# Attention on TensorE: six products of the identity ahead of each half level, and a block ring of two banks

**Profiler page.** How to read it: one execution, slowest core, us unless ns; L and a number is a source line. 1 busy time by engine, 2 the same in 40 slices (tenths; PEclk the granted TensorE clock), 3 DMA queues, 4 the chain that set the end, 5 groups by cost and what they waited for, 6 DMA issues and landing times.

```text
span 2867.9 us, 49961 instructions
## 1 busy us (share of the span) xinstructions
PE 2446.5 (85%) x22049; PEld 2162.9 (75%) x22049; DVE 1626.0 (57%) x2498; ACT 897.5 (31%) x1421; POOL 249.2 (9%) x196
## 2 busy tenths in 40 slices
PE   1365556555659999999999999999999999999999
PEld 1354445444558888869999999989999998999998
DVE  7888988898649888855334333333333333333333
ACT  2243224322249999941111111111111112111111
POOL 0000000000006666620000000000000000000000
PEclk8565667576669999999999999999999999999999
DMA  1002210211141000010000000000000000000001
GB/s 50 29 35 60 60 27 35 81 60 27 38 160 45 1 1 1 1 44 23 23 1 23 23 14 9 23 23 1 23 23 23 1 23 23 1 23 23 1 12 56
DMA packets 62279, 82.02 MB, mean 29 GB/s; under 512 B 27504, under 2 KB 44144, under 8 KB 62064
## 3 DMA queue, kind: packets, MB, share of 16 engines
q1 hardware_dynamic: 62064, 78.83, 8.5%
HBM read 64.67 MB, written 14.16 MB: 27 GB/s over the span
## 4 chain that ended last, share of the span: by engine, by line
PE 72%; DVE 5%; ACT 2%; issue 2%; DMA 1%; POOL 0%; SPq 0%; ACTq 0%; DVEq 0%
PE bank L795 23%; PE bank L797 23%; PE bank L796 23%; DVE KQ L423 1%; DVE W L423 1%; PE bank L392 1%; PE bank L356 1%; PE bank L369 1%; ACT AT L612 1%; DVE entry L423 1%; PE bank L308 0%; DVE QK L423 0%; DVE blk L552 0%; DMA Wg<-in_moe_w_gate 0%; POOL gl L931 0%
## 5 line engine op out<-in xcount | busy, mean ns | idle before, releaser
L1161 ACT ACTIVATE Hh<-bank 128x512 fp32r<-128x512 f32 x384 | 230.4, 600 | 1309.2 <-PE bank L797 1309.2
L1109 DVE SCALAR_TENSOR_TENSOR Hl<-bank,Hh 128x512 fp32r<-128x512 f32 x384 | 265.6, 692 | 522.5 <-ACT Hh L1161 522.0
L795 PE MATMUL bank<-W2h,Hh 128*128 128x384 f32 x1536 | 514.3, 335 | 0.0
L797 PE MATMUL bank<-W2h,Hl 128*128 128x384 f32 x1536 | 514.1, 335 | 0.0
L796 PE MATMUL bank<-W2l,Hh 128*128 128x384 f32 x1536 | 513.7, 334 | 0.0
L1125 DVE SCALAR_TENSOR_TENSOR acc<-bank,Pw,acc 128x384 f32<-128x384 f32 x336 | 207.5, 618 | 412.7 <-PE bank L797 411.9
L797 PE MATMUL bank<-x_rest,W1l 128*128 128x512 f32 x960 | 374.8, 390 | 0.0
L796 PE MATMUL bank<-x_rest,W1h 128*128 128x512 f32 x960 | 374.6, 390 | 0.0
L795 PE MATMUL bank<-x_rest,W1h 128*128 128x512 f32 x960 | 373.8, 389 | 0.0
L795 PEld LDWEIGHTS bank<-W2h,Hh 128*128 128x128 f32 x1536 | 288.4, 188 | 3.1
L796 PEld LDWEIGHTS bank<-W2l,Hh 128*128 128x128 f32 x1536 | 288.4, 188 | 3.1
(11 more groups left out here) (165 smaller groups left out, 3565.8 us busy)
## 6 DMA issues: line engine op xcount, KB each, us to landing
entry<-in_moe_w SPq DMA_DIRECT2D x32, 768.0 KB, 5.4
x_rest<-x_store SPq DMA_DIRECT2D x10, 768.0 KB, 7.7
entry<-in_a_re SPq DMA_DIRECT2D x8, 576.0 KB, 3.9
entry<-in_a_im SPq DMA_DIRECT2D x8, 576.0 KB, 6.1
entry<-in_q SPq DMA_DIRECT2D x8, 576.0 KB, 6.3
K<-in_k SPq DMA_DIRECT2D x8, 576.0 KB, 7.5
Vs<-in_v SPq DMA_DIRECT2D x8, 576.0 KB, 6.4
x_store<-yh SPq DMA_DIRECT2D x16, 288.0 KB, 3.4
```

The lines of the kernel that those rows point to most:

```text
L795: pe.matmul(out, ah, bh, start=first, stop=False)
L797: return pe.matmul(out, al, bh, start=False, stop=last)
L1109: ve.scalar_tensor_tensor(out=Hl[hb][:, f, :], in0=bank[f][:, :], scalar=0.0, in1=Hh[hb][:, f, :].bitcast(F32), op0=ALU.max, op1=ALU.subtr ...
L1161: ac.activation(Hh[hb][:, f, :], bank[f][:, :], ACT.Relu).then_inc(A.sem, A.tick("hidden_high", u, n, f))
```

**Starting point.**

| what | value |
|---|---|
| time, median of 3 runs | 2864.07 us |
| profiled execution, time / span | 2869.19 us / 2867.9 us |
| mean granted TensorE clock over the span | 0.897 |
| TensorE busy, whole span | 2446.5 us (85%) |
| VectorE busy, whole span | 1626.0 us (57%) |
| TensorE busy, of 100 us, 200 to 300 / 900 to 1000 us | 57.38 / 98.83 us |
| VectorE busy, of 100 us, 200 to 300 / 900 to 1000 us | 86.78 / 89.33 us |
| granted clock, 200 to 300 / 900 to 1000 us | 0.64 / 1.00 |

**Computes.**

```python
for t in range(S):
    ar, ai = (a_re_n[:, :, t, :, None], a_im_n[:, :, t, :, None])
    new_re = ar * S_re - ai * S_im
    new_im = ar * S_im + ai * S_re
    kv = np.einsum('bhd,bhe->bhde', k[:, :, t], v[:, :, t])
    S_re, S_im = (new_re + kv, new_im)
    y[:, :, t] = np.einsum('bhd,bhde->bhe', q[:, :, t], S_re)
...
x = _moe_ref(x=x, **moe_kwargs)
return _moe2_ref(x=x, **moe2_kwargs)
```

**Modification.** Ahead of each of the 12 half levels of a unit TensorE multiplies the identity with itself six times, 128 by 128, into bank 2. Nothing reads the result. The blocks' ring has the two banks 0 and 1, so that each block waits for the reader of the block two before it, where it was three.

```diff
         def block_bank(u, nb):
-            return bank[(u * N_BLOCKS + nb) % 3]
+            return bank[(u * N_BLOCKS + nb) % 2]
 
         def wait_block_bank(u, nb):
 
-            if nb >= 3 and nb - 3 < len(LEVELS) * 2:
-                pe.wait_ge(V.sem, V.at("blk", u, nb - 3))
-            elif nb >= 3:
-                pe.wait_ge(A.sem, A.at("off_diagonal", u, nb - 3))
+            if nb >= 2 and nb - 2 < len(LEVELS) * 2:
+                pe.wait_ge(V.sem, V.at("blk", u, nb - 2))
+            elif nb >= 2:
+                pe.wait_ge(A.sem, A.at("off_diagonal", u, nb - 2))
             elif u:
-                pe.wait_ge(A.sem, A.at("off_diagonal", u - 1, N_BLOCKS + nb - 3))
+                pe.wait_ge(A.sem, A.at("off_diagonal", u - 1, N_BLOCKS + nb - 2))
...
         def tensor_attention():
+            def keep_busy():
+
+                for _ in range(6):
+                    pe.matmul(bank[2][:, 0:P], ident[:, :], ident[:, :], start=True, stop=True)
+
...
                 for li, size, half in small_blocks():
+                    keep_busy()
                     if li:
                         pe.wait_ge(V.sem, V.at("scaled", u, half, li - 1))
                     wait_block_bank(u, nb)
```

**After the run.** The edit cost 1.5% of the run time.

The kernel took 2909.93 us (median of four runs, 2904.49 to 2916.11) against 2865.51 us before (the three runs given above and a fourth): a ratio of 1.0152, with a 95% interval from 1.0138 to 1.0166. That is some 44 us more. The profiled executions differ by 36.2 us in span (2904.1 against 2867.9 us).

A forecast was written before the change was run, and what follows sets the result against it. VectorE was taken to set the pace, except in the VectorE-TensorE chain at each unit's head. Half levels two to four at +0.9, -0.5, -0.5 us and the ring's 0.9 made +0.8 us a unit, 7 over eight: 2871 us, range 2845 to 2910.

The forecast's parts named there:

- a case thought unlikely: At a unit's head, with TensorE's clock staying low: three times 2.8 us exposed, some 65 us over eight units.
- Later in a unit they lie in TensorE's idle time: After a unit's head, the added products fill time in which TensorE is idle; only about three at the start lie on the chain.
- The price of six products: Ahead of each half level on TensorE: 2.8 us at the low clock, 1.4 us at the full one, as estimates.
- close enough gaps for the full clock there: At a unit's head, six products per half level bring the full clock: half level's products 1.51 to 1.03 us, state products 2.80 to 1.4.
- gave the fourth half level -0.5 us: Fourth half level of a unit: products +1.4 us, state products ahead -1.4, its own products -0.5, so -0.5 us.
- the 6.1 us of waits: VectorE's waits for the blocks at a unit's first three updates, taken as the most the clock can give back there.
- The second was forecast at +0.9 us: Second half level of a unit: added products +1.4 us, its own products at the full clock -0.5 us.
- the third at -0.5: Third half level of a unit, with state products ahead: +1.4 - 1.4 - 0.5 = -0.5 us.
- The ring of two: At a unit's end, products must wait for the first of the copies: some 0.9 us on the path to the next unit.

**Why the prediction was right in its direction and wrong in its size.**

The main cause of the slower kernel: the products ahead of the fourth and fifth half level of each unit stand in the chain from VectorE's update to TensorE and back, and they run at half the clock, 2.89 us a set. Without these two sets the kernel took 2875.3 us, with all of them 2909.9 (before: 2865.5). With TensorE kept at work in the idle waits just ahead of them, so that the clock stayed at 1.00, all sets together took 2879.5 us. Where the two sets were left out, the clock fell to 0.50 all the same; so most of the loss needs both, the products in this place and the low clock.

- **The direction, the range and the place.** The forecast was 2871 us, slightly slower, through products that lie on the chain at the head of a unit: some 7 us of loss, where 44 were measured. The range ended at 2910 us, and 2909.93 lies inside it by 0.07 us: the range held only because it was stretched to cover most of a case thought unlikely, and that it reached just far enough is luck. The place was right: the first five half levels alone gave 2904.4 us, the other seven alone 2873.3, both with the ring of two. "Later in a unit they lie in TensorE's idle time" held, but for the last unit.
- **The price of six products.** The forecast was 2.8 us at the low clock and 1.4 at the full one; the trace shows 2.7 to 2.9 and 1.5 to 1.6. It was right by luck, through two errors that cancel: an instruction of 128 columns was put at 0.47 us by the columns, where it takes some 0.23 at the low clock (2.8 / 12), and a product was taken for one instruction, where it is two.
- **The step that failed.** The prediction had the products "close enough gaps for the full clock there", and gave the fourth half level -0.5 us. The clock did reach 1.00, and held it through the second and third half level; the third's wait fell from 0.68 to 0.36 us. But the gap that lets it fall is not ahead of the blocks, where the products were put. It is ahead of the state products (from which the running states are made), 2.67 us in which TensorE waits for VectorE to empty a bank, and a second one of 3.08 us. After the first the granted clock was 0.50 for 10 us, and VectorE's wait for the fourth half level went from 2.25 to 4.41 us instead of falling by 0.5. The idle wait could be read in the trace before (2.70 us, in the same place), but the sum never asked what TensorE would do in it. Two readings of the trace before bear on it. The prediction compared a window of 8.90 us of work at a clock of 0.84 with one of 7.03 us at 0.50 and looked for more work to raise the clock; the window between them, shown below, had the least work, 6.86 us, and still 0.84. And the 6.1 us of waits that it read as those of a unit's first three updates are those of the second to the fourth; the first had waited nothing.

```profile
450.00:460.00 10.00, 6.86 (x225) 5.90 (x226) 6.22 (x10) 9.00 (x14) 0.00 (x0) 0.84 0.01 3
```

- **Half levels left out of the sum.** The forecast counted the products of the second, third and fourth half level only, not those of the first and the fifth. The first cost 1.51 us a unit at the full clock, the fifth 2.03. The second was forecast at +0.9 us, but its wait fell by 0.36; the third at -0.5, and its wait fell by 0.32. The head was forecast at about 0 and measured at +5.0 us in the unit examined. With the sets of the fourth and fifth left out, the head measured +0.3 us: 0.8 more at the first three half levels, 0.5 less at the fourth. So for three of the five the clock did give back nearly what the products cost.
- **The ring of two.** Forecast 0.9 us a unit, some 7 us; alone it cost 4 us over eight units. But it did not simply add: the products alone, in a kernel that kept three banks, had 0.88%, the ring alone 0.15%, together 1.52%. Some 14 us come of the two together; in the traces they lie in the waits at the small and the large blocks, and why is not settled.
- **The case set aside.** "At a clock that stays low", three exposed sets a unit, 65 us, was thought less likely. The measured case lay between: two sets a unit at the low clock.

The Trainium skill, page "TensorE: Matmul & The Clock Gate", section "HAM oscillation — how this bites in real kernels", tells of a wait for a DMA between bursts of matmuls that sends TensorE back to the low clock, so that every burst starts slow. The trace agrees, though the wait here was for VectorE: 2.67 us idle, then 0.50. The same page, in "Loop structure matters more than you think", has VectorE's copy out of PSUM as something that does not break the fast clock, in a loop whose next matmuls follow at once. Here they had to wait for that copy, and the clock fell.

**What to carry to other kernels.**

Before filler work is given to an engine to keep its clock up, list every idle wait of that engine in the stretch, by what ends it, and put the filler into the wait behind which the clock falls; filler that stands behind that wait pays its own time, at the low clock. Even so nothing was won here: with filler in the two idle waits (2.67 and 3.08 us) the kernel took 2879.5 us, and no kernel with added products came down to the 2865.5 us without any. Filler in those two waits alone was not run. What filler costs depends on whether the consumer has other work meanwhile: here the same products cost almost nothing at seven half levels of a unit, and two of the other five carried 35 of the 44 us. And a gain of clock on the page is no gain of time: the change raised it from 0.897 to 0.934 over the span and lost 44 us.

**What the runs showed of the hardware.**

A plain f32 product of 128 by 128 on TensorE is two instructions in the trace, some 0.12 us each at the full clock, 2.4 GHz (20 in 2.50 us), and twice that at the low one, 1.2 GHz (12 in 2.89 us). After the idle wait of 2.67 us the clock did not fall at once but a little later: the sixteen state instructions that followed took 2.26 us, between the 1.56 of the full clock and the 2.80 of the low one. And it stayed at 0.50 through 4.62 us of work in the next 5 us.
